# Token order over three rounds, VectorE making the low weight parts of the first rounds, in a fused attention and two-layer mixture-of-experts kernel

## The diff under test

DVE takes the low parts of the weights of rounds 0 and 1 entirely and of six of the eight tiles of round 2 (`low_weights`), which POOL had; POOL then has only the gathers of rows until round 2, and its loop starts at round 3. ACT casts the high parts of round 0's weights in the places of the usual pattern. The token order's arithmetic on DVE, which stood in rounds -1 and 0, is spread over rounds -1, 0 and 1; PE's `find_order` is in round 1. SP sends the loads of rounds 1 and 2 ahead of the order's store and those of round 3 behind it, and only then waits for the store and reads the indices. The loops of all engines begin one or two rounds later.

```diff
--- before.py
+++ after.py
@@ -412,11 +412,17 @@
                 sp.dma_start(raw[:, j, :], wts[bass.ds(u, 1), :, j * QW:j * QW + QW].rearrange(
                     "u p c -> (u p) c")).then_inc(raw_ready[j], 16)
 
-            for j in range(NQ):
-                sp.wait_ge(split_done, NQ + j + 1)
-                load_quarter(sp, 2, j, raw_ready)
+            def weights_of_round(p):
+
+                for j in range(NQ):
+                    sp.wait_ge(split_done, p * NQ + j + 1)
+                    load_quarter(sp, p + 1, j, raw_ready)
+
+            weights_of_round(1)
+            weights_of_round(2)
             sp.wait_ge(order_found, 1)
             sp.dma_start(tok_dram.rearrange("(t p) -> p t", p=P), tokd[:, :], allow_slow_non_contiguous=True).then_inc(tok_stored, 16)
+            weights_of_round(3)
             sp.wait_ge(tables_ready, 1)
             sp.wait_ge(tok_stored, 16)
             for c in range(E, CHUNKS):
@@ -425,7 +431,7 @@
                     sp.dma_start(idx_all[:, 2 * c + h:2 * c + h + 1],
                                  tok_dram[bass.ds(at + h * P, P)].rearrange("(p a) -> p a", a=1)).then_inc(idx_more, 16)
             prev = sp.value_load(last_i[0:1, :], min_val=E - 2, max_val=CHUNKS - 2)
-            with sp.Fori(1, prev) as p:
+            with sp.Fori(3, prev) as p:
                 u = sp.value_load(own_i[0:1, bass.ds(p + 2, 1)], min_val=0, max_val=E - 1)
                 for j in range(NQ):
                     sp.wait_ge(split_done, p * NQ + (NQ + j + 1))
@@ -465,15 +471,18 @@
             gather(idx_all[:, 0:2])
             pool.wait_ge(xT_psum, 2)
             gather(idx_all[:, 2:4])
-            lows(0, 0, 4)
             pool.wait_ge(idx_next, 1)
-            lows(0, 4, 5)
             gather(idx_now)
-            lows(0, 5, NQ)
+            pool.wait_ge(idx_next, 2)
+            gather(idx_now)
+            pool.wait_ge(idx_next, 3)
+            gather(idx_now)
+            pool.wait_ge(split_done, 3 * NQ + 6)
+            lows(2, 6, NQ)
             pool.wait_ge(count_ready, 1)
             prev = pool.value_load(last_i[0:1, :], min_val=E - 2, max_val=CHUNKS - 2)
             last = prev + 1
-            with pool.Fori(1, last) as p:
+            with pool.Fori(3, last) as p:
                 lows(p, 0, 4)
 
                 pool.wait_ge(idx_next, p + 1)
@@ -604,15 +613,18 @@
             x_high_part(-1, 0)
             x_high_part(-1, 1)
             relu_high(-1, 0)
-            chunk(-1, [(), (), (), (), (), ((1, 0),), ((1, 1), (1, 2)), ((1, 3), (1, 4))], beside=(4, gate_exps))
+            chunk(-1, [(), (), ()] + usual[3:], beside=(5, gate_exps))
             relu_high(0, 0)
             act.wait_ge(off_ready, 1)
             y_high_part(0)
-            chunk(0, [(), ((0, 5), (0, 6))] + usual[2:])
+            chunk(0)
+            relu_high(1, 0)
+            y_high_part(1)
+            chunk(1)
             act.wait_ge(tables_ready, 1)
             prev = act.value_load(last_i[0:1, :], min_val=E - 2, max_val=CHUNKS - 2)
             last = prev + 1
-            with act.Fori(1, prev) as p:
+            with act.Fori(2, prev) as p:
                 relu_high(p, 0)
                 y_high_part(p)
                 chunk(p)
@@ -1074,9 +1086,20 @@
 
                 nc.vector.tensor_copy(idx_now[:, :], idx_all[:, bass.ds(c * 2, 2)]).then_inc(idx_next, 1)
 
-            def chunk(p, final=False, beside=None):
+            def low_weights(p, j):
+
+                dve.wait_ge(high_act, p * NQ + (j + 1))
+                nc.vector.tensor_tensor(ring[:, j, 1, :], raw[:, j, :], ring[:, j, 0, :].bitcast(F32),
+                                        ALU.subtract).then_inc(split_done, 1)
+
+            splits = [(), ((0, 6),), ((0, 7),), ((1, 0),), ((1, 1),), ((1, 2),), ((1, 3),), ((1, 4), (1, 5))]
+
+            def chunk(p, final=False, beside=None, turns=None):
                 for f in range(1, KF):
                     hidden_part(p, f)
+                    if turns:
+                        for after, j in turns[f]:
+                            low_weights(p + after, j)
                     if not final and f in (4, 5):
                         x_low_part(p + 1, f - 4)
                     if not final and f == 5:
@@ -1091,17 +1114,21 @@
             x_low_part(-1, 0)
             x_low_part(-1, 1)
             hidden_part(-1, 0)
-            chunk(-1, beside={1: [token_rounds], 2: [token_offsets], 3: [token_homes, gate_logits],
-                              4: [lambda: spot(lanes, 0, homes_ready, [0])], 5: [gates],
-                              6: [gate_parts, lambda: spot(lanes, 0, homes_ready, [1])], 7: [lambda: pack(0)]})
+            chunk(-1, beside={1: [token_rounds], 2: [token_offsets, token_homes], 3: [gate_logits], 6: [gates]},
+                  turns=[(), (), ()] + splits[3:])
             hidden_part(0, 0)
             y_low_part(0)
-            chunk(0, beside={1: [lambda: pack(1)], 2: [number_extras], 3: [choose_extras], 5: [read_order],
-                             6: [read_extras], 7: [write_tables]})
+            chunk(0, beside={1: [lambda: spot(lanes, 0, homes_ready, [0])], 2: [gate_parts],
+                             3: [lambda: spot(lanes, 0, homes_ready, [1])], 5: [lambda: pack(0)],
+                             6: [lambda: pack(1)]}, turns=splits)
+            hidden_part(1, 0)
+            y_low_part(1)
+            chunk(1, beside={1: [number_extras], 3: [choose_extras], 5: [read_order],
+                             6: [read_extras], 7: [write_tables]}, turns=splits)
             dve.wait_ge(count_ready, 1)
             prev = dve.value_load(last_i[0:1, :], min_val=E - 2, max_val=CHUNKS - 2)
             last = prev + 1
-            with dve.Fori(1, E - 3) as p:
+            with dve.Fori(2, E - 3) as p:
                 hidden_part(p, 0)
                 y_low_part(p)
                 chunk(p)
@@ -1395,10 +1422,11 @@
             turn_x(-1, 1)
             hidden(-1, 0)
             chunk(-1)
-            chunk(0, beside=(3, find_order))
+            chunk(0)
+            chunk(1, beside=(3, find_order))
             pe.wait_ge(count_ready, 1)
             prev = pe.value_load(last_i[0:1, :], min_val=E - 2, max_val=CHUNKS - 2)
-            with pe.Fori(1, prev) as p:
+            with pe.Fori(2, prev) as p:
                 chunk(p)
             chunk(prev, final=True)
             pe.wait_ge(order_found, 1)
```

## The computation

```python
# 1 attention: B, H, S, D = 2, 8, 768, 64, with 8 global and 96 local keys
scores = scale * q @ k.T + bias            # masked to global and local keys
x = softmax(scores) @ v                    # -> x: (1536, 512)
# 2 sparse experts: E, D, F = 8, 512, 1024
logits = xn @ en.T / tau                   # rows and expert embeddings normalised
expert_idx = argmax(logits, axis=1)
gate_w = softmax(logits)[arange(N), expert_idx]
for e in range(8):
    mask = expert_idx == e
    out[mask] = gate_w[mask, None] * (maximum(x[mask] @ w1[e], 0) @ w2[e])
# 3 dense experts: E2 = 4, same widths, all tokens
p = domain_probs / domain_probs.sum(-1, keepdims=True)
for e in range(4):
    result += p[:, e:e+1] * (maximum(out @ w1[e], 0) @ w2[e])
```

## The kernel as it stood

| | |
|---|---|
| time, median of 3 runs | 873.78 us (873.02 to 875.21) |
| span of the profiled execution | 872.8 us |
| PE busy | 837.8 us (96%) |
| DVE, ACT, POOL busy | 281.3, 260.2, 292.1 us |
| PE busy in 150 to 160 us | 6.47 of 10.00 us, granted clock 0.83 |
| PE busy in 210 to 215 us | 1.69 of 5.00 us, granted clock 0.63 |
| PE busy in 220 to 340 us | 119.94 of 120.00 us |
| a set of 12 matmuls of a round, at full clock (167.17 us) | 1.60 us, a new set each 1.44 us |
| low part of a raw tile on POOL (L281, 96 of them) | 2,408 ns mean |

### Profiler output for the unedited kernel

One profiled execution on the slowest core, in us unless ns is written; L12 is line 12 of the kernel. 1 busy time (PEld: TensorE's weight loads), 2 busy tenths in 40 slices (PEclk: granted clock), 3 DMA queues, 4 the chain that ended last, 5 costly groups with the idle time before them and its releaser, 6 DMA issues.

```text
span 872.8 us, 13838 instructions
## 1 busy us (share of the span) xinstructions
PE 837.8 (96%) x4897; PEld 708.8 (81%) x4897; DVE 281.3 (32%) x797; ACT 260.2 (30%) x576; POOL 292.1 (33%) x163
## 2 busy tenths in 40 slices
PE   8999969787999999999999999999999999999996
PEld 5666649787999999888888888888888888888884
DVE  5877765981222222121212121212121212121211
ACT  4888864333555554111111111111111111111110
POOL 1460012774999886200055000155000155010101
PEclk9999989998999999999999999999999999999998
DMA  4666731535866666100023000023000000010101
GB/s 174 227 234 233 254 118 29 170 53 162 291 209 195 196 197 188 49 0 1 1 74 118 1 0 0 0 76 117 1 0 0 0 0 0 1 48 0 48 0 48
DMA packets 28024, 76.67 MB, mean 88 GB/s; under 512 B 6600, under 2 KB 6984, under 8 KB 27984
## 3 DMA queue, kind: packets, MB, share of 16 engines
q1 hardware_dynamic: 25584, 68.30, 25.0%
q0 software_dynamic: 2400, 7.87, 2.9%
HBM read 69.85 MB, written 6.30 MB: 87 GB/s over the span
## 4 chain that ended last, share of the span: by engine, by line
PE 88%; DVE 5%; DMA 2%; issue 2%; ACT 1%; SPq 1%; POOL 0%; DVEq 0%; ACTq 0%
PE ps L1362 30%; PE ps L1369 30%; PE ps L1323 8%; PE ps L1309 8%; PE ps L1203 3%; PE ps L1215 3%; PE ps L1229 3%; PE ps L1151 1%; DMA token_of<-tokd 1%; PE ps L1243 1%; SPq L425 1%; PE ps L1298 1%; DMA raw<-wts 0%; ACT arena L520 0%; DVE x1T L1056 0%
## 5 line engine op out<-in xcount | busy, mean ns | idle before, releaser
L1362 PE MATMUL ps<-x2T,ring 128*128 (+1 forms) x1152 | 275.0, 389 | 0.0
L1369 PE MATMUL ps<-ring,h 128*128 128x512 f32 x1152 | 274.8, 389 | 0.0
L1369 PEld LDWEIGHTS ps<-ring,h 128*128 128x128 f32 x1152 | 216.3, 188 | 44.8
L1362 PEld LDWEIGHTS ps<-x2T,ring 128*128 128x128 f32 x1152 | 216.2, 188 | 44.7
L281 POOL TENSOR_TENSOR ring<-raw,ring 128x1024 fp32r<-128x1024 f32 x96 | 229.7, 2408 | 56.7 <-ACT ring L585 54.1
L1119 DVE SCALAR_TENSOR_TENSOR h<-ps,h 128x512 fp32r<-128x512 f32 x96 | 66.4, 692 | 398.2 <-ACT h L628 398.2
L628 ACT ACTIVATE h<-ps 128x512 fp32r<-128x512 f32 x96 | 57.5, 599 | 458.0 <-PE ps L1362 458.0
L498 POOL CAST ring<-raw 128x1024 fp32r<-128x1024 f32 x24 | 24.9, 1039 | 296.6 <-PE ps L1362 255.6
L1323 PE MATMUL ps<-hT,ring 128*128 128x256 f32 x768 | 105.7, 289 | 13.0 <-DVE hT L1061 11.4
L1323 PEld LDWEIGHTS ps<-hT,ring 128*128 128x128 f32 x768 | 98.2, 195 | 14.8 <-DVE hT L1061 7.7
L1309 PE MATMUL ps<-x1T,ring 128*128 (+1 forms) x768 | 102.5, 285 | 1.7 <-DVE x1T L1056 1.7
(11 more groups left out here) (155 smaller groups left out, 412.8 us busy)
## 6 DMA issues: line engine op xcount, KB each, us to landing
raw<-wts SPq DMA_DIRECT2D x96, 512.0 KB, 4.1
win<-qkv SPq DMA_DIRECT2D x32, 320.0 KB, 3.1
win<-qkv SPq DMA_DIRECT2D x8, 384.0 KB, 4.7
x_rows<-xrow SPq DMA_DIRECT2D x12, 256.0 KB, 3.1
xrow<-consts SPq DMA_DIRECT2D x1, 768.0 KB, 4.5
xg<-x_rows,idx_now POOLq DMA_INDIRECT x14, 4.9
result<-acc,tokd POOLq DMA_INDIRECT x12, 2.7
idx_all<-token_of SPq DMA_DIRECT2D x10, 0.5 KB, 2.0
```

Source lines behind the costliest of these rows:

```text
L1362: ins = nc.tensor.matmul(ps[:, 4 + f % 2, :], w1(wp, f, k), x2T[:, xp * KD + k, bass.ds(g * 512, 512)], start=(k == 0 and n == 0), stop=(k ...
L1369: ins = nc.tensor.matmul(ps[:, t, :], h2[:, f % 2, hp_, t * P:t * P + P], w2(wp, f, 0, DM), start=(f == 0 and n == 0), stop=(f == KF - 1 a ...
```

## Forecast, written ahead of the run

PE was taken to bound the kernel. In rounds -1 to 1, 13.0 us of waits and 4 us of slow matmuls go, about 1 us is left for small new waits: 873.8 - 16 = 857.8 us, range 854.5 to 863.5 us.

## Measured

New time over old: 0.9786, so faster.

The changed kernel takes 855.22 us (median of 4 runs, 854.23 to 856.14); the kernel before took 873.40 us on the same chips (4 runs, 872.62 to 875.21). The ratio is 0.9786, 95% interval 0.9773 to 0.9798: faster by 18.2 us.

A forecast was written before the change was run, and what follows sets the result against it.

The forecast's parts named there:

- POOL holds DVE: Rounds -1 and 0: while POOL made low parts, a DVE operation on 12 elements took 2.17 us and PE stood 3.53 us.
- A low part costs DVE 1.2 us: DVE's 22 new low parts: 1.2 us each, estimated from a 128x1008 operation of 1.20 us; POOL needed 2.5 us each.
- The rival: DVE's low parts cost 2.4 us, about 31 us a round against PE's 24.3: about 877 us; chance of slower 0.03.
- The slack of the hidden part covers DVE's work: Expert rounds: the hidden part has over 4 us of slack, so none of DVE's low parts and order arithmetic reaches PE.
- SP's order: Index reads fall into round 2, over ten microseconds before the following weights; the store delays only round 3's loads, needed 16 us later.
- 13.0 us of waits: PE, rounds -1 to 1: waits of 11.4 us for hidden parts and 1.6 us for output parts of DVE go.
- 4 us of slow matmuls: PE after the two long waits: sets of 12 took 2.77 and 2.92 us against 1.60; about 4 us in all goes.
- 1 us of small new waits: Allowance of about 1 us for small new waits, left in the sum against the gains.

## Looking back

### Why the prediction was right, and where it was off

The prediction said 857.8 us (854.5 to 863.5) and faster with a chance of 0.94; measured were 855.2 us, 18.2 us faster where 16 were forecast.

**The main cause.** In the first three expert rounds (-1 to 1) PE stood still for 13.04 us of 91.28 us, and now for none of 72.68 us. Two separate causes made that. First, while POOL subtracted, DVE operations with two SBUF inputs or in a scalar form over SBUF were held, and the hidden parts that PE needs (the low parts of the hidden activations, which PE multiplies next) stood behind them in DVE's order: with only the low parts of the weights moved to DVE, and the ACT casts that go with them, the kernel took 861.48 us instead of 873.78 us, 12.3 us less. Second, SP sent the weights of round 2 only behind the store of the token order and the reads from it: with only SP's order changed the kernel before took 866.68 us instead of 873.50 us, 6.8 us less. Together, with the arithmetic in its old places, they gave 19.3 us. The second is not to be had in every setting: with SP's new order and the arithmetic spread over three rounds, but POOL making the low parts, the kernel took 875.56 us, no gain at all.

**POOL holds DVE: right.** The prediction took an operation on 12 elements of 2.17 us beside a running POOL as the sign. In the changed kernel the same instruction takes 0.17 us. Ten useless subtractions on POOL brought the long operations and a wait of 4.01 us back and cost 9.5 us. The Trainium skill ("SBUF — State Buffer", "SBUF: two separate sides") calls it an exclusive lock that lasts a whole instruction; the trace of the kernel before agrees, 2.17 us against POOL instructions of 2.35 us. But the lock was not always given back between two POOL instructions: with POOL making the low parts in the changed kernel, one operation stayed held through five of them, 12.15 us, and that measurement decides what a hold can cost.

**A low part costs DVE 1.2 us: right, on a reading that was loose.** It was an estimate from an operation of 1.20 us on 128x1008, said to have run while POOL stood still. It was a bf16 operation, and POOL was not still: it ran an instruction of a gather from 161.96 us on, for 1.23 us, which did not hold DVE. Measured are 1.21 to 1.23 us for the 22 low parts, with the transfer engines busy for 0.69 of the time at 150 to 170 us. The rival, in which they cost DVE 2.4 us as they cost POOL and the kernel takes about 877 us, did not come. DVE's total busy time did not even grow (281.3 and 281.1 us), as its other work is no longer held.

**The slack of the hidden part covers DVE's work: right.** PE waits for nothing from the first matmul of the rounds on. It covers more than was used: with the arithmetic left in two rounds the kernel took 854.52 us against 855.22 us, so the spread over three rounds did nothing. The prediction gave the spread no term of its own; beside a POOL that made the low parts, the kernel with the spread and the new places of ACT's casts took 875.56 us where the one without them took 866.68 us, both with SP's new order.

**SP's order: right, with less room than said.** The prediction gave the loads behind the store of the token order some 16 us until they are needed. The first was sent at 198.72 us and cast at 213.08 us, after ACT had stood for 2.26 us: the room was 12.1 us. Only because the hidden parts have slack did PE not see it. With the index reads ahead of these loads as well the kernel took 860.45 us, 5.2 us more, and ACT stood for 10.38 us.

**The sum: the terms that were mis-sized.** It was 13.0 us of waits and 4 us of slow matmuls won, 1 us of small new waits lost. The 13.0 us were right to 0.1 us. "About 1 us for small new waits" was wrong: there are none. And "about 4 us" for slow matmuls was too small: PE's busy time for the same 614 matmuls fell by 78.24 - 72.68 = 5.56 us. Behind the waits of 3.53 and 4.75 us five entries of the timeline of the kernel before were longer than at full clock by 1.17, 0.45, 1.32, 0.91 and 0.33 us, 4.2 us in all, which is what the prediction had counted. The other 1.4 us go with the new starts after the seven waits, where a set of 12 takes 1.70 us or more and does not overlap the one ahead of it, while it adds 1.44 us in an unbroken row; that split is worked out from the rows and was not tested by itself. Together 13.0 + 5.6 = 18.6 us in these rounds, beside 18.2 us between the medians.

### What to carry to other kernels

When small DVE operations take about as long as the POOL instruction that runs beside them, as 2.17 us beside 2.35 us here, POOL's instructions are the price, and it is paid by whatever stands behind those operations in DVE's order: a subtraction of 1.2 us on DVE was cheaper than the same of 2.4 us on POOL, even on the engine that was late. A side job of a transfer queue (a store, a wait for it, small reads behind it) belongs behind the loads that the main loop wants next; ask for each load how long it has: one that was sent behind such a store could be used only 14 us later. And a wait of the busiest engine costs more than its length: 13.0 us of waits came with 5.6 us of slower matmuls.

### What the runs showed of the hardware

One DVE operation can be held through a whole row of POOL instructions: 12.15 us and 11.55 us over five subtractions in 11.71 us each, although in the kernel before, over 151 to 158 us, DVE's operations of 2.17, 2.04 and 1.93 us got in between two of them every time. What decides between the two was not found; both kernels had POOL instructions without a gap, and both had operations with two SBUF inputs.

In these rounds of all runs the first set of 12 matmuls behind a wait of 3.20 to 7.25 us took 2.53 to 2.93 us, and behind the shorter ones (0.25 to 2.82 us) 1.67 to 1.70 us. One exception took 2.72 us behind a wait of 1.76 us, in the kernel before with only SP's order changed; it came 6.3 us after a set behind a wait of 3.54 us. The kernel before itself has such a pair, 3.53 and then 1.67 us, just as far apart, and there the second set took 1.70 us, so what makes the exception is open. In the kernel before the mean granted clock was 0.83 over 150 to 160 us and 0.63 over 210 to 215 us, the two stretches with the long waits, so TensorE was at 1.2 GHz for a part of each, against 1.00 (2.4 GHz) where it runs through.

Behind the store of the token order (7 KB, in pieces of 4 bytes) the transfer engines were busy while they moved little. This is the changed kernel's windows row for 200 to 210 us, with eight 512 KB tiles in part waiting behind the store: DMA share 0.99 at 61 GB/s.

```profile
200.00:210.00 10.00, 10.00 (x85) 9.97 (x85) 6.49 (x15) 4.95 (x9) 2.34 (x2) 1.00 0.99 61
```

The tiles themselves were slow in that stretch. The view of transfers gives packets, MB and share of 16 engines for their queue, over 202 to 207 us and then over 213 to 218 us:

```profile
q1 hardware_dynamic: 49, 0.20, 81.0%
```

```profile
q1 hardware_dynamic: 509, 1.87, 94.8%
```

That works out at 1.3 us a packet in the first stretch and 0.15 us in the second. In the kernel before, the stretch behind its store (191 to 197 us), where only the gathered rows move, has a DMA share of 0.62 at 39 GB/s. Why the packets behind such a store are slow was not tested.
